# A fused retention, channel MLP and spatial gating kernel: second weights' first rests in slot five, first token tile rounded in smaller groups over slots six and seven, hidden rests ahead of token rests

**Trace summary.** The page is one execution under the profiler, slowest core; times in us unless marked ns, Lnnn a source line. Parts: engine busy times, 40 slices in busy tenths (PEclk is TensorE's granted clock), DMA queues, the critical chain, the costliest instruction groups (busy, mean ns, idle before and its releaser), DMA issues.

```text
span 483.7 us, 8542 instructions
## 1 busy us (share of the span) xinstructions
PE 468.4 (97%) x3176; PEld 418.4 (87%) x3176; DVE 332.5 (69%) x643; ACT 232.8 (48%) x540; POOL 129.0 (27%) x110
## 2 busy tenths in 40 slices
PE   8999986999998999999998999999999999999997
PEld 4788785989897988888897888888998889999997
DVE  4888878769999988556779978555772775521530
ACT  2765754546658555434557555433552752221212
POOL 2285952223443312222243212221232040000000
PEclk9999998999999999999999999999999999999999
DMA  8999502083222222022222222112214300011003
GB/s 288 409 306 312 197 1 87 18 303 118 87 88 89 87 88 88 5 84 87 88 87 89 88 87 88 39 50 87 88 45 186 130 0 1 1 66 65 1 0 131
DMA packets 19929, 50.31 MB, mean 104 GB/s; under 512 B 1456, under 2 KB 3120, under 8 KB 18608
## 3 DMA queue, kind: packets, MB, share of 16 engines
q1 hardware_dynamic: 19472, 49.24, 29.3%
q10 hardware_dynamic: 416, 0.53, 0.3%
HBM read 46.61 MB, written 3.15 MB: 103 GB/s over the span
## 4 chain that ended last, share of the span: by engine, by line
PE 87%; DVE 7%; DMA 2%; ACT 2%; issue 1%; SPq 0%; DVEq 0%; ACTq 0%
PE bank L1231 10%; PE bank L1142 8%; PE bank L1144 8%; PE bank L1145 8%; PE bank L1126 7%; PE bank L1128 7%; PE bank L1129 7%; PE bank L1246 7%; PE bank L1184 2%; PE bank L1182 2%; PE bank L1183 2%; PE bank L995 2%; DVE w1cl L791 2%; PE bank L1040 2%; PE bank L1034 2%; DVE bl L797 1%
## 5 line engine op out<-in xcount | busy, mean ns | idle before, releaser
L432 POOL TENSOR_TENSOR w2l<-w2raw,w2h 128x512 fp32r<-128x512 f32 x48 | 67.9, 1418 | 207.6 <-ACT w2h L547 207.6
L1126 PE MATMUL bank<-bh,w1ch 128*128 128x256 f32 x336 | 95.6, 284 | 7.7 <-DVE hl L816 6.5
L1129 PE MATMUL bank<-bh,w1cl 128*128 128x256 f32 x336 | 95.0, 283 | 0.0
L1128 PE MATMUL bank<-bl,w1ch 128*128 128x256 f32 x336 | 94.9, 282 | 0.0
L1126 PEld LDWEIGHTS bank<-bh,w1ch 128*128 128x128 f32 x336 | 63.9, 190 | 16.0 <-DVE w1cl L791 5.8
L1142 PE MATMUL bank<-hh,w2h 128*128 128x512 f32 x192 | 76.2, 397 | 0.0
L1144 PE MATMUL bank<-hl,w2h 128*128 128x512 f32 x192 | 76.1, 397 | 0.0
L1145 PE MATMUL bank<-hh,w2l 128*128 128x512 f32 x192 | 75.0, 391 | 0.0
L1128 PEld LDWEIGHTS bank<-bl,w1ch 128*128 128x128 f32 x336 | 63.9, 190 | 5.5
L808 DVE TENSOR_TENSOR c<-bank,p 128x256 f32<-128x256 f32 x72 | 30.3, 421 | 50.3 <-PE bank L1129 41.2
L1129 PEld LDWEIGHTS bank<-bh,w1cl 128*128 128x128 f32 x336 | 63.7, 190 | 0.0
(11 more groups left out here) (119 smaller groups left out, 893.2 us busy)
## 6 DMA issues: line engine op xcount, KB each, us to landing
w1raw<-w SPq DMA_DIRECT2D x24, 512.0 KB, 5.1
w2raw<-w SPq DMA_DIRECT2D x24, 512.0 KB, 4.1
att<-attn SPq DMA_DIRECT2D x7, 1152.0 KB, 8.3
att<-attn SPq DMA_DIRECT2D x10, 384.0 KB, 5.3
out_T<-stage SPq DMA_DIRECT2D x7, 384.0 KB, 2.3
wsp_raw<-w_sp SPq DMA_DIRECT2D x1, 2304.0 KB, 8.3
winraw<-w_in SPq DMA_DIRECT2D x1, 2048.0 KB, 9.3
tab<-decay SPq DMA_DIRECT2D x7, 258.0 KB, 4.7
```

Source lines behind the costliest of these rows:

```text
L432: nc.gpsimd.tensor_tensor(w2l[h][:, :], w2raw[n % 2][:, h, :], raw(w2h[h])[:, :], ALU.subtract).then_inc(w2_lo, 1)
L1126: mm(o, w1ch[k][:, q, s], bh[:, q, c, :], start=(opens and c == 0), stop=False, skip_group_check=True)
L1128: mm(o, w1ch[k][:, q, s], bl[:, q, c, :], start=False, stop=False, skip_group_check=True)
L1129: m = mm(o, w1cl[k][:, q, s], bh[:, q, c, :], start=False, stop=(c == 1), skip_group_check=True)
```

**Starting point.**

| | before |
|---|---|
| median of 3 runs | 486.72 us (486.66 to 487.55) |
| the profiled execution's own time | 485.45 us |
| its span | 483.7 us |
| TensorE matmul (PE) busy | 468.4 us, 97% |
| VectorE (DVE) busy | 332.5 us, 69% |
| ScalarE (ACT) busy | 232.8 us, 48% |
| GpSimd (POOL) busy | 129.0 us, 27% |
| PE on the chain that ended last | 87% |

**Reference program.**

```python
# retention
for t in range(S):
    state = gamma * state + k[t] (x) v[t]
    y[t] = scale * q[t] @ state
x = y, heads side by side                     # [2, 768, 512]
# low rank mix over positions, then a channel MLP
u = x + (x^T @ U @ V)^T                       # rank 32
x = u + relu(u @ w_ch1) @ w_ch2               # 512 -> 2048 -> 512
# spatial gating
h = relu(x @ w_in)                            # 512 -> 1024, halves u and v
v_n = (v - mean(v)) / sqrt(var(v) + 1e-6)
out = (u * (w_spatial @ v_n + b_spatial)) @ w_out
```

**Patch.** It acts in three places, and in one of names only. (1) The two halves of the second weights of step 0 (`w2`) are rounded and their rests formed in slot five (i = 4); the load of this block trades places with the second `w1` load; the first two roundings of `w1` for step 1 are done in slot six. (2) The rounding of the first token tile's operands 2 to 6, before in one group at the end of slot seven, is spread: 2 and 3 after the score copies of slot seven, 4 after its `p_round`, 5 and 6 at its end. (3) On VectorE the hidden rests come ahead of other work: in step 0 ahead of the last two `w1` rests and `u_add`; in the last step of a token tile the rests of the next tile's operands 2 to 6 all follow the hidden rests. (4) `w1ch` and `w1cl` become halves of one tile, at the same addresses; the other three hunks of this kind (GpSimd, ScalarE, TensorE) only use the new name.

```diff
@@ sbuf
-            w1ch[k], o = at(f"w1ch{k}", o, [P, NQ, 2 * P], f32r)
-            w1cl[k], o = at(f"w1cl{k}", o, [P, NQ, 2 * P], f32r)
+            w1c[k], o = at(f"w1c{k}", o, [P, 2, NQ, 2 * P], f32r)
@@ sync
-                if i == 0:
-                    load_w1(0)
-                elif i == 2:
-                    load_w1(1)
-                elif i == 3 or i == 4:
-                    load_w2(i - 3)
+                if i == 0 or i == 3:
+                    load_w1(i // 3)
+                elif i == 2 or i == 4:
+                    load_w2(i // 2 - 1)
@@ gpsimd
                 elif i == 4:
                     first_weight_rest(range(4, NQ))
+                    rest_w2(0, 0)
+                    rest_w2(0, 1)
...
+                    if n > 1:
+                        rest_w2(n - 1, 1)
                     if n:
-                        rest_w2(n - 1, 1)
-                    rest_w2(n, 0)
+                        rest_w2(n, 0)
@@ scalar
                 elif i == 3:
                     round_w1(0, range(2, NQ))
+                elif i == 4:
+                    round_w2(0, 0)
+                elif i == 5:
+                    round_w1(1, range(0, 2))
+                elif i == 6:
+                    round_b(0, range(2, 4))
                 p_round(i - 1)
+                if i == 4:
+                    round_w2(0, 1)
+                elif i == 6:
+                    round_b(0, range(4, 5))
...
                 elif i == 6:
-                    round_b(0, range(2, NQ))
+                    round_b(0, range(5, NQ))
...
-                    else:
+                    elif n > 1:
                         round_w2(n - 1, 1)
-                    round_w1(n + 1, range(0, 2))
+                    if n:
+                        round_w1(n + 1, range(0, 2))
...
                     relu_hid(n, 1)
-                    round_w2(n, 0)
+                    if n:
+                        round_w2(n, 0)
@@ vector
                     sum_c(n, 1)
                     rest_w1(n + 1, range(4, 5))
+                    sum_c(n, 2)
+                    if n:
+                        rest_w1(n + 1, range(5, 6))
+                    rest_hid(n, 0)
+                    if n:
+                        rest_w1(n + 1, range(6, 7))
+                    rest_hid(n, 1)
+                    if n == 0:
+                        rest_w1(n + 1, range(5, 6))
+                    rest_hid(n, 2)
+                    if n == 0:
+                        rest_w1(n + 1, range(6, 7))
+                        u_add(NI - 1)
                     if final:
-                        rest_b(t + 1, range(2, 4))
-                    sum_c(n, 2)
-                    if n == 0:
-                        u_add(NI - 1)
-                    rest_w1(n + 1, range(5, 6))
-                    rest_hid(n, 0)
-                    if final:
-                        rest_b(t + 1, range(4, 5))
-                    rest_hid(n, 1)
-                    rest_w1(n + 1, range(6, 7))
-                    if final:
-                        rest_b(t + 1, range(5, 6))
-                    rest_hid(n, 2)
-                    if final:
-                        rest_b(t + 1, range(6, 7))
+                        rest_b(t + 1, range(2, NQ))
```

More of the change, by code:

```diff
@@ L96, in retention_mlp_spatial_gating_kernel @@
         bl, o = at("bl", o, [P, NQ, 2, HT], f32r)
-        w1ch, w1cl, w1raw, w2raw, w2h, w2l, hh, hl = ([None, None] for _ in range(8))
+        w1c, w1raw, w2raw, w2h, w2l, hh, hl = ([None, None] for _ in range(7))
         o = W1C_AT
         for k in range(2):
-            w1ch[k], o = at(f"w1ch{k}", o, [P, NQ, 2 * P], f32r)
-            w1cl[k], o = at(f"w1cl{k}", o, [P, NQ, 2 * P], f32r)
+            w1c[k], o = at(f"w1c{k}", o, [P, 2, NQ, 2 * P], f32r)
         o = W1R_AT
@@ L409, in first_weight_rest @@
                     pool.wait_ge(w1_hi, q + 1)
-                    nc.gpsimd.tensor_tensor(w1cl[0][:, q, :], w_operand(0, q), raw(w1ch[0])[:, q, :],
+                    nc.gpsimd.tensor_tensor(w1c[0][:, 1, q, :], w_operand(0, q), raw(w1c[0])[:, 0, q, :],
                                             ALU.subtract).then_inc(w1_lo, 1)
@@ L529, in round_w1 @@
                         act.wait_ge(pr_done, NQ * (n - 2) + q + 1)
-                    nc.scalar.activation(w1ch[k][:, q, :], w_operand(k, q), ACT.Copy).then_inc(w1_hi, 1)
+                    nc.scalar.activation(w1c[k][:, 0, q, :], w_operand(k, q), ACT.Copy).then_inc(w1_hi, 1)
             def round_b(t, qs):
@@ L790, in rest_w1 @@
                     dve.wait_ge(w1_hi, NQ * n + q + 1)
-                    nc.vector.tensor_tensor(w1cl[k][:, q, :], w_operand(k, q), raw(w1ch[k])[:, q, :],
+                    nc.vector.tensor_tensor(w1c[k][:, 1, q, :], w_operand(k, q), raw(w1c[k])[:, 0, q, :],
                                             ALU.subtract).then_inc(w1_lo, 1)
@@ L1125, in product @@
                     s = slice(c * P, (c + 1) * P)
-                    mm(o, w1ch[k][:, q, s], bh[:, q, c, :], start=(opens and c == 0), stop=False,
+                    mm(o, w1c[k][:, 0, q, s], bh[:, q, c, :], start=(opens and c == 0), stop=False,
                        skip_group_check=True)
-                    mm(o, w1ch[k][:, q, s], bl[:, q, c, :], start=False, stop=False, skip_group_check=True)
-                    m = mm(o, w1cl[k][:, q, s], bh[:, q, c, :], start=False, stop=(c == 1), skip_group_check=True)
+                    mm(o, w1c[k][:, 0, q, s], bl[:, q, c, :], start=False, stop=False, skip_group_check=True)
+                    m = mm(o, w1c[k][:, 1, q, s], bh[:, q, c, :], start=False, stop=(c == 1), skip_group_check=True)
                 m.then_inc(pr_done, 1)
```

**Effect.** New time over old: 0.9874, so faster.

| | before | after |
|---|---|---|
| median | 487.55 us (486.66 to 488.62, 5 runs) | 481.02 us (480.03 to 483.16, 5 runs) |
| ratio, 95% interval | | 0.9874 (0.985 to 0.9898), so 5.0 to 7.3 us less |
| the profiled execution's own time, span | 485.45 us, 483.7 us | 483.16 us, 481.3 us |
| PE, DVE busy | 97%, 69% | 98%, 66% |
| PE, DVE on the chain that ended last | 87%, 7% | 92%, 3% |

The ratio is the recorded estimate for the pair of kernels; the bare quotient of the two medians is 0.9866. One run of the kernel before beside the last experiment took 930.73 us, is counted as a slow one and stands in no comparison.

What follows compares the result with a forecast made beforehand. TensorE was taken to bound the kernel nearly everywhere, with VectorE the bound behind step 0. The terms 3.0 + 1.5 + 2.5 + 1.4 - 0.4 = 8.0 us gave 478.7 us, range 476.8 to 481.5.

Steps and rivals of the forecast that it cites:

- The wait behind step 0: Behind step 0, the chain to the last hidden rest ends 3.0 us sooner; a wait of about 1.2 us stays.
- The clock: At TensorE's restart behind step 0, a shorter gap should keep the granted clock at full speed, about 1.5 us more.
- The split of the roundings: At about 60 us, splitting the roundings removes the last slot's wait for a queued score copy, giving 1.4 us.
- The tile switches: In the last step of the first two token tiles, token rests move behind hidden rests; twice 1.25 us gives 2.5 us.
- The price in slot five: Two `w2` rests on GpSimd in slot five may slow VectorE there and hold up a mask: 0.4 us back.
- The mechanism for a slower time: Traded loads arrive late, ScalarE stands at slot five's `w2` rounding, later slots slip, to about 489 us; slower given 0.03.

Runs made afterwards that it cites:

- the last experiment: Kernel before with only the `w2` rounding and rests moved to slot five, traded loads and two early `w1` roundings included: 483.11 us, ratio 0.9935.

**Why the prediction was right in its sign and in three of its gains, and wrong in the fourth.**

The kernel takes 481.02 us in place of 487.55, ratio 0.9874. Forecast were 478.7 us: 8.0 us less, of which 6.5 came. The main cause is the stretch behind step 0, where TensorE waited 4.01 us for the hidden rests (step 0 is the first weight step of the channel MLP) and now waits 1.07 us; with the clock that stays up it makes 4.30 us in the traces.

**The wait behind step 0, forecast 3.0 us: right, 2.94 us.** The prediction took the work ahead of the last hidden rest off VectorE's chain and GpSimd's work from beside it. (It left a wait of about 1.2 us, where 4.0 - 3.0 gives 1.0; measured were 1.07.) Two things lengthened the chain on VectorE: a sum of `u` and a `w1` rest stood ahead of the last hidden rest, and two GpSimd subtractions ran beside it. Each part was tried alone. With only VectorE's order in step 0 changed the wait was 2.15 us and the kernel took 484.82 us; with only the GpSimd rests moved to slot five, 1.87 us and 483.11 us; with both (roundings and token rests left as before), 1.06 us and 481.93 us, and in the changed kernel 1.07 us. The kernel before took 486.93 and 486.54 us beside them. So the gains are 1.86, 2.14 and 2.94 us: both count, about alike, and together they give less than their sum, as they share a term: the last `w1` rest, taken off the chain by the order, costs 1.48 us there beside GpSimd but 0.42 us without it. That difference of 1.06 us is what 1.86 + 2.14 has over 2.94.

That GpSimd's work stretches VectorE's is shown by moving it. Which operations it stretches is read from rows and was not tried: they differ in where the operands lie. With the order alone changed, a `w1` rest with both inputs in SBUF took 1.50 us beside GpSimd's subtraction, and the next VectorE operation, a hidden rest with one input in a PSUM bank, took its usual 0.41 us while GpSimd was still at work. The kernel before has the same at its first tile switch, beside GpSimd's work from 155.01 to 159.34 us: a token rest from SBUF took 1.44 us, the sum behind it, with one input in a bank, 0.41 us, and a weight sum from SBUF behind that 1.18 us. That agrees with the Trainium skill, page "SBUF — State Buffer", section "Who interferes with whom": a VectorE instruction with two SBUF inputs contends with a GpSimd instruction that reads SBUF; one with at most one, outside the modes that use both port pairs, does not.

**The clock, forecast 1.5 us: right, 1.36 us.** TensorE's granted clock was 0.50 at 80 to 82 us before and 1.00 there after. What the stretch gained beyond the shorter wait is 4.30 - 2.94 = 1.36 us. The two kernels with one part each kept full clock there in their traces, and the same subtraction gives 1.34 us for both (12.51 and 12.23 us in place of 15.71, waits shorter by 1.86 and 2.14). That is more than an accident of two traces: all runs of the kernel before that count in the comparisons beside the experiments had a mean granted clock of 0.993 or 0.996, and the three variants of the changed kernel that keep both parts, whose wait was 1.06 or 1.07 us, were at 0.999 or 1.000 in all twelve runs. The changed kernel itself was at 1.000 in four of five runs; in the fifth, at 0.996, the trace has the fall at 16 to 24 us and none at this restart. In between, the result is mixed: with a wait of 2.15 us in the trace the mean was 0.996 in four of five runs, and those runs were 1.2 to 1.9 us slower than the fifth; with 1.87 us it was 0.996 in one of four. A run without a trace gives the mean only: that its fall lies at this restart is inferred from the size, and how long it waited there is not known. The two levels are those of the Trainium skill, page "TensorE: Matmul & The Clock Gate", section "What's actually happening", 1.2 and 2.4 GHz; the trace agrees, as matmuls of 256 columns started every 0.21 us at the slow restart (80.23, 80.44, 80.66 us) and every 0.12 us in the same place after (79.15, 79.27, 79.39 us). The clock fits why the times go by leaps: the order alone brought 2.1 us, little more than its 1.86 us of wait; the move alone, with the clock up in three of four runs, 3.4 us, near 2.14 + 1.36; both 5.0 us, against 4.30 us in the traces.

**The split of the roundings, forecast 1.4 us: right in mechanism, 0.95 to 1.3 us.** With the roundings of the first token tile in one group, TensorE waits 1.44 us for the score copy behind them. The traces give 1.32 us over two slots, the medians with and without the split 0.95 us (481.93 against 480.98, the token rests in their old place in both).

**The tile switches, forecast 2.5 us: wrong, and the step that failed.** The prediction said that the token rests move behind the hidden rests, and counted the whole of two waits of 1.25 us as won. It looked at who waits for the hidden rests and not at who stands behind the token rests. That is the first sum of the next step, which TensorE wants two products later. At the first switch the five rests ran for 4.7 us, one of them 1.78 us beside GpSimd, and `product(8, 3)` then waited 1.62 us for the sum; at the second switch 1.53 us. From step 7 to step 9 the traces differ by 0.05 us. With VectorE's old order put back in every step but 0, the token rests with it, and all else kept, the kernel took 480.98 us, the same. With the new place kept and the sum listed ahead of the last two rests, it took 478.18 us, 2.8 us less: the gain was real, and the order within VectorE's program kept it. That kernel lies 0.5 us under the 478.7 us forecast.

**The price in slot five, forecast 0.4 us: not paid.** The score and `xT` copies of slots four to seven keep their distances of before (28.25 us from the first to the last, 28.29 after), though GpSimd's two `w2` rests took 3.11 us in slot five. The mechanism for a slower time, loads that come late, did not show: ScalarE's `w2` rounding started at 42.11 us right behind the score copy.

So 3.0 + 1.5 + 1.4 of the forecast came nearly whole (2.94 + 1.36 + 1.32 = 5.6 us in the traces, 6.0 us in the medians of the experiments), 2.5 us did not, and 0.4 us was feared for nothing. The two medians differ by 6.5 us; what lies between that and the 5.6 us of the traces was not followed further and is within the interval of 5.0 to 7.3 us. The time is within the range, at its upper end, because the range left 2.8 us above the forecast and so had room for the missing 2.5 us; the step at the tile switches failed all the same.

**What to carry to other kernels.**

When work is moved behind the instruction that someone waits for, list what stands behind its new place and ask who wants that next; here 2.5 us of waits for hidden rests became 3.2 us of waits for sums. Look at what runs beside the chain as well as at what stands in it: moving the GpSimd work, which had slack, to another stage was worth about as much as reordering VectorE (2.14 and 1.86 us). And a gap of TensorE can be worth more than its length: where the clock fell in it, it cost 1.36 us more, so that closing half of it brought that part in some runs and not in others.

**What the runs showed of the hardware that had not been expected.**

Whether the clock fell differed from run to run of one kernel: with only VectorE's order in step 0 changed, which waited 2.15 us in its trace, one run kept full clock and four did not, for 1.2 to 1.9 us. The first 24 us of the changed kernel showed a fall too. In its trace TensorE waited 1.12 us and 0.66 us close together at about 15 and 17 us, and the granted clock from 16 to 20 us was 0.70:

```profile
12.00:16.00 4.00, 2.88 (x42) 2.35 (x40) 1.53 (x3) 2.12 (x5) 0.11 (x1) 1.00 1.04 394
16.00:20.00 4.00, 3.34 (x38) 2.79 (x38) 2.50 (x7) 2.12 (x5) 2.01 (x2) 0.70 0.99 397
20.00:24.00 4.00, 4.00 (x51) 3.41 (x50) 3.38 (x7) 2.69 (x6) 0.00 (x0) 0.87 0.93 383
```

The other four runs of the same kernel had a mean clock of 1.000 and were 2.1 to 3.1 us faster. The start differs in every trace: ScalarE's first score copy of slot three came at 21.92 us before, at 22.33 to 23.20 us in the five variants and at 25.05 us here. The DMA engines were busy nearly all of that stretch (share 0.93 to 1.04), which suggests that the start depends on when loads land; that, and which load it was, was not tried.

Nor is it always VectorE that is stretched. At the first tile switch of the kernel before, two VectorE operations with both inputs in SBUF kept their usual 0.41 and 0.68 us (at 155.48 and 155.82 us) beside a GpSimd subtraction that began at 155.01 us and, by the rough spans of that engine, ended after 157.60 us, where one alone takes 1.29 us.
